# Order of the first three expert blocks reversed, with their weight prefetch put ahead of the padding stores

**Profile.** One profiled execution on the slowest core, in us unless ns is written; L12 is line 12 of the kernel. 1 busy time (PEld: TensorE's weight loads), 2 busy tenths in 40 slices (PEclk: granted clock), 3 DMA queues, 4 the chain that ended last, 5 costly groups with the idle time before them and its releaser, 6 DMA issues.

```text
span 1082.8 us, 28306 instructions
## 1 busy us (share of the span) xinstructions
PE 1027.6 (95%) x11853; PEld 958.5 (89%) x11853; DVE 720.0 (66%) x1429; ACT 478.7 (44%) x705; POOL 155.9 (14%) x140
## 2 busy tenths in 40 slices
PE   4688998999999999999999999999999999999995
PEld 4686788789889888888889999999999999999994
DVE  5986577467467566633366877767767776776774
ACT  2612423522622622512345555646546564654563
POOL 0000000020011011012123411211121112112111
PEclk8588999899999999999999999999999999999998
DMA  9131121132123023011566653525242524625221
GB/s 365 55 133 40 41 85 55 41 116 85 41 97 104 3 93 108 2 55 40 211 213 223 143 154 45 169 39 159 45 139 68 160 52 116 198 45 168 40 43 22
DMA packets 48234, 108.48 MB, mean 100 GB/s; under 512 B 3856, under 2 KB 35088, under 8 KB 46224
## 3 DMA queue, kind: packets, MB, share of 16 engines
q1 hardware_dynamic: 36064, 84.80, 23.6%
q0 software_dynamic: 10992, 20.70, 10.0%
q10 hardware_dynamic: 1088, 1.65, 0.5%
HBM read 146.83 MB, written 29.51 MB: 163 GB/s over the span
## 4 chain that ended last, share of the span: by engine, by line
PE 86%; DVE 6%; ACT 4%; issue 2%; DMA 1%; POOLq 0%; DVEq 0%; SPq 0%; ACTq 0%
PE ps L1547 39%; PE ps L1703 20%; PE ps L1595 7%; PE ps L1513 2%; PE ps L1508 2%; PE ps L1398 2%; PE ps L1489 2%; PE ps L1427 2%; PE ps L1499 2%; PE ps L1410 2%; PE ps L1608 2%; DVE prod L937 1%; DVE x L940 1%; PE ps L1453 1%; PE ps L1463 1%
## 5 line engine op out<-in xcount | busy, mean ns | idle before, releaser
L1547 PE MATMUL ps<-xr,wr_in 128*128 128x512 f32 x972 | 240.3, 401 | 3.7 <-DVE xr L982 1.9
L1703 PE MATMUL ps<-w2r,hbT 128*128 128x384 f32 x1320 | 236.9, 336 | 0.0
L1703 PEld LDWEIGHTS ps<-w2r,hbT 128*128 128x128 f32 x1320 | 227.7, 188 | 1.4 <-DVE hbT L1205 1.4
L1547 PEld LDWEIGHTS ps<-xr,wr_in 128*128 128x128 f32 x972 | 181.7, 191 | 43.8 <-ACT h L701 2.6
L1547 PE MATMUL ps<-xbT,w1r 128*128 128x256 f32 x1728 | 211.0, 283 | 0.0
L1547 PEld LDWEIGHTS ps<-xbT,w1r 128*128 128x128 f32 x1728 | 210.1, 192 | 0.0
L595 POOL DMA_INDIRECT out_rows<-yb,idx x55 | 91.4, 1662 | 382.5 <-DVE yb L1217 294.7
L1028 DVE TENSOR_TENSOR w1r<-w1s,w1r 128x768 fp32r<-128x768 f32 x128 | 121.2, 957 | 19.3 <-ACT w1r L739 16.9
L755 ACT ACTIVATE hbT<-ps 128x512 fp32r<-128x512 f32 x96 | 57.3, 597 | 169.5 <-PE ps L1547 169.4
L739 ACT CAST w1r<-w1s 128x768 fp32r<-128x768 f32 x128 | 104.5, 828 | 24.7 <-DMA w1s<-in_we 24.7
L1028 DVE TENSOR_TENSOR w2r<-w2s,w2r 128x768 fp32r<-128x768 f32 x128 | 113.8, 952 | 1.1 <-ACT w2r L743 1.1
(11 more groups left out here) (205 smaller groups left out, 1119.0 us busy)
## 6 DMA issues: line engine op xcount, KB each, us to landing
w1s<-in_we SPq DMA_DIRECT2D x32, 1536.0 KB
w2s<-in_we SPq DMA_DIRECT2D x32, 1536.0 KB
kq_s<-in_kq SPq DMA_DIRECT2D x12, 1024.0 KB, 4.9
xb<-rows SPq DMA_DIRECT2D x25, 402.0 KB, 3.7
kv_s<-in_kv SPq DMA_DIRECT2D x24, 384.0 KB, 3.8
k_early<-in_kq SPq DMA_DIRECT2D x12, 512.0 KB, 4.0
out_rows<-padrow SPq DMA_DIRECT2D x13, 384.0 KB, 4.0
w_in<-in_w_blocks SPq DMA_DIRECT2D x3, 1152.0 KB, 13.9
```

Of the source, the lines that this page charges most:

```text
L1547: mm = pe.matmul(dst, w, m, start=(n == 0), stop=(n == len(todo) - 1))
L1703: mm = pe.matmul(ps[:, 6 + h, 0:MD], hbT[:, a, f, h * P:h * P + P], w2r[par][:, b, f], start=(f == 0 and n == 0), stop=(f == FT2 - 1 and n ...
```

**Starting point.**

| | before |
|---|---|
| median of 3 runs | 1083.69 us (1079.23 to 1084.74) |
| profiled execution | 1084.74 us, span 1082.8 us |
| mean granted TensorE clock | 0.966 |
| PE busy | 1027.6 us (95%) |
| DVE busy | 720.0 us (66%) |
| ACT busy | 478.7 us (44%) |
| hardware DMA queue of SyncE (q1) | 84.80 MB, 23.6% of 16 engines |

**Task.**

```python
def reference(**kwargs):
    attn_out = _attn_ref(**attn_kwargs)                 # (4, 8, 768, 48)
    x = np.ascontiguousarray(attn_out.transpose(0, 2, 1, 3)).reshape(B * S, H * D)
    x = _moe_ref(x=x, **moe_kwargs)                     # max(x@w1, x@w2, x@w3) @ w_out
    return _moe2_ref(x=x, **moe2_kwargs)

def _moe2_ref(x, w_gate, w_noise, noise, w1, w2):       # N, D, E, F = 3072, 384, 8, 1024
    logits = x @ w_gate
    noisy_logits = logits + np.log1p(np.exp(x @ w_noise)) * noise
    top2 = np.argpartition(-noisy_logits, 2, axis=1)[:, :2]
    ...
    for e in range(E):
        for k in range(2):
            mask = top2[:, k] == e
            h = np.maximum(x[mask] @ w1[e], 0.0)
            out[mask] += top2_w[mask, k, None] * (h @ w2[e])
```

**Change tried.** Two edits. On SyncE's queue, the weight prefetch for block 2 (`prefetch_w(0)`) stands ahead of the padding stores instead of behind them. In the early table, the places of the first three blocks, counted in half blocks, are 0, 2, 4 with first rows 0, 256, 512, instead of 4, 2, 0 with 512, 256, 0: the same three blocks in the opposite order.

```diff
@@ -493,8 +493,8 @@
             sp.wait_ge(s_w2r, 4)
             load_w2(1)
             prefetch_x(0, 0, False)
+            prefetch_w(0)
             store_padding()
-            prefetch_w(0)
             sp.wait_ge(s_tab, 2)
             sp.wait_ge(s_pad, 16 * E)
             sp.wait_ge(s_scat, 16 * 2 * SUB * T)
@@ -547,8 +547,8 @@
 
                 grouped = slot_no[:, 0:4 * HALF].rearrange("p (g n) -> p g n", n=4)
                 for first, tensor, pattern in ((BLOCK, early_steps[:], [[BLOCK, N // BLOCK]]),
-                                               (2 * (PEEL - 1), early_at[:], [[-2, PEEL]]),
-                                               (BLOCK * (PEEL - 1), early_row[:], [[-BLOCK, PEEL]]),
+                                               (0, early_at[:], [[2, PEEL]]),
+                                               (0, early_row[:], [[BLOCK, PEEL]]),
                                                (0, span_region[:], [[0, 2], [REGION, E]]),
                                                (P, steps_of[:, 0], [[BLOCK, N // BLOCK]]),
                                                (0, steps_of[:, 1], [[BLOCK, N // BLOCK]]),
```

**Estimate beforehand.** The prediction took TensorE to bound the touched stage, busy 18.00 of 18.00 us per block, so only waits outlasting its slack count. No matmul added and no such wait summed to 0 us: 1084.0 us, range 1079.0 to 1089.0.

**Effect.** New time over old: 1.0072, so slower.

| | before | after |
|---|---|---|
| median, 8 runs each | 1081.2 us (1077.32 to 1085.04) | 1088.68 us (1086.65 to 1092.68) |
| ratio | | 1.0072, 95% interval 1.0049 to 1.0094 |
| profiled execution | 1084.74 us, span 1082.8 us | 1095.08 us, span 1093.2 us |
| mean granted TensorE clock | 0.966 | 0.971 |
| PE busy | 1027.6 us (95%) | 1029.5 us (94%) |

The profiled execution after is slower than all eight timed ones, so its waits may be longer than usual; a second profile of the same kernel has a span of 1088.6 us.

A forecast was written before the change was run, and what follows sets the result against it.

The forecast's parts named there:

- within half a per cent: Whole kernel: time stays within half a per cent of before; chance 0.77.
- slower: Whole kernel: the change makes it slower; chance 0.17, against 0.06 for faster.
- the sum: TensorE's total over the touched blocks: 0 us, with 1 to 3 us of slack left.
- strongest way to slower: Loads, padding and scatter hold queues longer, block 3's weights land 5 us later still, TensorE waits 5 to 8 us; about 1090 us.
- the padding ends some 5 us later than before, near 610 to 613: Padding stores behind block 2's loads: end about when the scatter frees the queue anyway, at 611.5 us.
- what frees the queue at 611.5: SyncE's queue before block 3's rows: the scatter frees it at 611.5 us; the rows then land near 617.
- 3.1 MB were counted as 9 us: Block 2's loads: at some 350 GB/s 3.1 MB takes 9 us, landing near 600 and 606 us.
- w2 was to be issued at 594.3: Block 2's w2 load on SyncE's queue: issued when block 1's w2 split ends, 594.3 us, not at 597.1.
- a slack of 1 to 3 us: Block 3's w1: landed at 621, split and copied by 627, needed at 628.4 us; 1 to 3 us of slack left.

**Why the prediction named the right danger and the wrong likeliest case.**

The prediction gave 1084.0 us with a range of 1079.0 to 1089.0, held "within half a per cent" for 0.77 likely and "slower" for 0.17. The kernel took 1088.68 us, inside the range by 0.3 us, but 0.72% slower (0.49% to 0.94%), where the sum had said 0 us. That it lies in the range is partly luck: the prediction started from 1083.69 us for the kernel before, whose median over more runs is 1081.2, and 0.72% on top of 1083.69 would have been 1091.5. In a second timing the change took 1089.26 us.

**The main cause.** The new order of the first three expert blocks moves a real 3.1 MB weight load to block 2, into the 15 us (587 to 602) in which the padding stores and the last scatter already fill the DMA engines. The new place of the prefetch puts that load ahead of SyncE's half of the padding in one queue. Block 3's rows must wait for all padding, and block 3's weight load stands behind the rows. With block 2's load left out and everything else as in the change, the stretch of blocks 1 to 3 took 52.83 us, exactly as before, and the kernel 0.14% more than before, against 63.12 us (60.12 in a second profile) and 0.72% (0.88%). In the second profile 5.3 of the 7.3 us that the stretch grew are waits of TensorE, and 1.6 are matmuls at a lower clock behind them.

**What was right.** TensorE is the bound and only waits past its slack cost. The loads were read rightly from the code: skipped for block 1, made for blocks 2 and 3, 3.14 MB more on SyncE's queue (84.80 to 87.94 MB). No work was added on TensorE. The chain of the "strongest way to slower" is the one that happened, padding, then block 3's rows, then its weights; it was given 5 to 8 us of waits, and the two profiles show 5.6 us (1.68 and 3.95) and 5.3 us (1.56 and 3.74) of them.

**The step that failed** is the term "the padding ends some 5 us later than before, near 610 to 613". Before, it had landed by 602 us. After, it landed at 618.2: at least 16 us later. The prediction also took the scatter for what frees the queue at 611.5. It was not: SyncE's wait for the scatter ended at 605.1, and what it waited for last was VectorE's table of the remaining blocks, written by 610.5. Block 3's rows left 18.3 us after block 1's first product before, and 26.2 and 24.4 us after it in the two profiles of the change. In the second of these the table was as early as before, and all 6.1 us are the padding's; in the first the table was 3.2 us late too. Three things were mis-sized:

- The rate. 3.1 MB were counted as 9 us at some 350 GB/s, a rate of all queues together, and block 2's w2 as landed near 606; ScalarE waited for it until 613.5. SyncE's queue had 4.79 MB to bring (loads and padding) and got 181 GB/s while ScalarE's padding and GpSimd's scatter and output rows shared the engines. The Trainium skill's page "DMA: Bandwidth & Descriptors", section "Queues, rings and completion order", says that every DMA engine takes turns between the queues that have work, and takes up what is in one queue's ring in order. The trace agrees as far as it goes: from 602 to 604 us GpSimd's, SyncE's and ScalarE's queues moved 0.30, 0.26 and 0.24 MB side by side, and SyncE's padding, behind its loads, was the last to land.
- The issue. w2 was to be issued at 594.3 and left at 595.98; the four padding stores behind it took 8.58 us to issue, not 4.29.
- What stands behind. The rows of block 3 left at 619.3 (predicted: near 611.5 to 613), its w1 at 621.5 (predicted: near 615), and that took 9.1 us to its first cast where 6.2 had been taken from block 4's load. So the cast began 9.5 us later than predicted (630.5 against 621), with a slack of 1 to 3 us to set against it.

**What was left out: the clock.** After the wait of 3.95 us the next 72 matmuls took 11.41 us instead of 8.79, 2.6 us more; in the second profile, after 3.74 us, they took 10.38, 1.6 us more. Each stretch of this view has its length, the engines' busy times, then the granted clock, DMA share and GB/s, for the kernel after the change:

```profile
632.00:636.00 4.00, 0.05 (x2) 0.03 (x1) 4.00 (x6) 3.55 (x6) 0.00 (x0) 0.86 0.66 236
636.00:638.00 2.00, 2.00 (x9) 2.00 (x10) 2.00 (x3) 1.75 (x3) 0.00 (x0) 0.50 0.12 14
638.00:640.00 2.00, 2.00 (x12) 2.00 (x11) 2.00 (x6) 0.00 (x0) 0.00 (x0) 0.50 0.89 297
640.00:642.00 2.00, 2.00 (x12) 2.00 (x12) 1.19 (x2) 0.60 (x1) 0.71 (x1) 0.57 1.04 424
642.00:644.00 2.00, 2.00 (x19) 2.00 (x19) 0.00 (x0) 0.00 (x0) 1.70 (x2) 1.00 0.66 172
```

TensorE idled, and the granted clock then stood at 0.50, the 1.2 GHz level, for over 4 us of full work before it came back to 1.00. A wait of nearly 4 us cost another 43% (1.59 of 3.74 us) to 66% (2.62 of 3.95 us) of itself.

**The two edits do not add.** The queue's edit alone changed nothing (ratio 1.0003, interval 0.9983 to 1.0024), since the loads that it moves are skipped in the old order of blocks. The blocks' new order alone cost 0.41% in one timing and 0.24% in another: the padding stood first then, and block 2's weights were late instead, 13.0 and 11.9 us from issue to first cast, for waits of 1.61 and 0.52 us. The lateness went on from there, as VectorE writes the table behind its split of those weights: block 3's rows left 22.6 and 21.5 us after block 1's start, against 18.3. Both edits together cost 0.72% and 0.88%, so the padding's place behind the loads is worth 3 to 7 us of it. Whoever comes second in that crowded stretch is late, and here it cost more when that was the padding.

**What stays open.** The first cast of block 3's w1 came 9.1 and 8.9 us after its issue with the whole change, and after 6.5 to 6.8 us with the order of blocks alone or with block 2's load left out; nothing here shows why. In the first profile after the change TensorE also waited 1.2 us for VectorE's part of block 1's activations, behind two ScalarE activations that began 3.84 and 2.44 us after the end of the one before, where 1.56 us is usual; the trace doesn't tell what held them, and the second profile has no such wait. With block 2's load left out the timed runs are 0.14% above before (interval 0.01% to 0.27%), while the profile shows no lost time in these blocks. Whether ScalarE's queue could have carried SyncE's half of the padding wasn't tried.

**What to carry to other kernels.**

Before a transfer is moved ahead of another in a queue, add up what stands in that queue until the last transfer that something waits for, and divide by the rate that this queue gets beside the others (181 GB/s here), not by that of all queues (298 GB/s in the same stretch). Look behind the wait that is seen in the trace, and read to the end of the list of waits: the padding's slack before the change was 8.5 us (602 to 610.5), hidden behind the scatter and then the table, and the change used it all and 7.7 us more. And read an order of tiles together with what it makes conditional loads do: here 0, 0, 1 and then 0 makes one load more than 1, 0, 0 and then 0, in the one place where there is no room for it.

**What the runs showed of the hardware.**

- What stands ahead in a queue can show in the issue itself: four stores of 402 KB took 4.29 us to issue with nothing real just ahead of them, and 8.58, 8.40 and 8.10 us behind 3.1 MB of loads. It is not the only thing that lengthens an issue: ScalarE's first store took 2.40 us with its own queue empty.
- The clock fell after a shorter wait, too. With block 3's load left out TensorE waited 2.56 us, the granted clock then was 0.50 from 620 to 622 us, and 48 matmuls took 10.13 us instead of 8.57. After waits of 1.61 and 1.68 us the next matmuls took 8.90 us against 8.79 and 8.60 against 8.57, nearly the usual time.
